# Attention, experts and a gated product in one kernel: a new order of the attention pipeline

**Trace summary.** One profiled execution on the slowest core, in us unless ns is written; L12 is line 12 of the kernel. 1 busy time (PEld: TensorE's weight loads), 2 busy tenths in 40 slices (PEclk: granted clock), 3 DMA queues, 4 the chain that ended last, 5 costly groups with the idle time before them and its releaser, 6 DMA issues.

```text
span 686.3 us, 10906 instructions
## 1 busy us (share of the span) xinstructions
PE 632.8 (92%) x3421; PEld 523.3 (76%) x3422; DVE 274.3 (40%) x609; ACT 258.6 (38%) x511; POOL 109.4 (16%) x230
## 2 busy tenths in 40 slices
PE   8788878666799999999989999999999999999995
PEld 7666656556588888888868888888888888888884
DVE  6566767663545554644652541113111113121110
ACT  2665656420644645646654521113211113111112
POOL 3014544463100000000030220000400001000002
PEclk9998998877899999999999999999999999999999
DMA  8973629105746657657494210000300000000001
GB/s 262 299 242 115 176 100 276 59 17 185 276 153 198 230 184 252 207 179 271 162 337 168 92 48 0 1 1 0 122 0 0 0 0 31 31 0 0 0 0 61
DMA packets 36027, 81.22 MB, mean 118 GB/s; under 512 B 2656, under 2 KB 14048, under 8 KB 35616
## 3 DMA queue, kind: packets, MB, share of 16 engines
q0 software_dynamic: 13296, 55.35, 23.2%
q1 hardware_dynamic: 22128, 24.49, 12.0%
q10 hardware_dynamic: 576, 1.05, 0.5%
HBM read 65.37 MB, written 15.51 MB: 118 GB/s over the span
## 4 chain that ended last, share of the span: by engine, by line
PE 80%; DMA 7%; issue 5%; ACT 3%; POOL 2%; DVE 2%; DVEq 0%; POOLq 0%; SPq 0%; ACTq 0%
PE wide L658 13%; PE wide L660 13%; PE wide L659 13%; PE bank L658 9%; PE bank L660 9%; PE bank L659 8%; PE bank L565 3%; PE bank L577 3%; DMA slot_x<-x_sorted 3%; PE wide L595 3%; DMA k_sb<-k_in 2%; PE wide L549 2%; PE wide L612 2%; PE wide L686 1%; DMA raw<-wab_in 1%
## 5 line engine op out<-in xcount | busy, mean ns | idle before, releaser
L659 PE MATMUL wide<-ffn_xT,wbuf 128*128 128x512 f32 x288 | 112.0, 389 | 0.0
L660 PE MATMUL wide<-ffn_xT,wbuf 128*128 128x512 f32 x288 | 112.0, 389 | 0.0
L658 PE MATMUL wide<-ffn_xT,wbuf 128*128 128x512 f32 x288 | 112.0, 389 | 0.0
L1200 DVE TENSOR_TENSOR prod<-wide,a_sb 128x512 f32<-128x512 f32 (+1 forms) x39 | 25.1, 649 | 194.9 <-ACT a_sb L896 194.9
L896 ACT ACTIVATE a_sb<-wide 128x512 f32<-128x512 f32 (+1 forms) x39 | 21.7, 564 | 195.3 <-PE wide L660 195.3
L1154 DVE TENSOR_TENSOR wbuf<-raw,wbuf 128x2048 f32 (+1 forms) x36 | 80.9, 2288 | 35.6 <-ACT wbuf L824 35.6
L824 ACT ACTIVATE wbuf<-raw 128x2048 f32 (+1 forms) x36 | 66.9, 1907 | 16.4 <-issue 8.7
L660 PEld LDWEIGHTS wide<-ffn_xT,wbuf 128*128 128x128 f32 x288 | 54.1, 188 | 11.3
L659 PEld LDWEIGHTS wide<-ffn_xT,wbuf 128*128 128x128 f32 x288 | 54.1, 188 | 11.3
L658 PEld LDWEIGHTS wide<-ffn_xT,wbuf 128*128 128x128 f32 x288 | 54.1, 188 | 11.1
L658 PE MATMUL wide<-wbuf,slot_xT 128*128 (+1 forms) x128 | 52.3, 408 | 5.1 <-DVE slot_xT L1161 3.0
(11 more groups left out here) (166 smaller groups left out, 1063.9 us busy)
## 6 DMA issues: line engine op xcount, KB each, us to landing
raw<-w_in POOLq DMA_DIRECT2D x16, 2048.0 KB, 9.9
raw<-wab_in POOLq DMA_DIRECT2D x3, 2048.0 KB, 9.3
k_sb<-k_in SPq DMA_DIRECT2D x12, 448.0 KB, 4.9
slot_x<-x_sorted SPq DMA_DIRECT2D x17, 257.0 KB, 2.7
y_sorted<-slot_y SPq DMA_DIRECT2D x16, 257.0 KB, 6.2
q_sb<-q_in SPq DMA_DIRECT2D x12, 256.0 KB, 3.3
v_own<-v_in SPq DMA_DIRECT2D x12, 256.0 KB, 4.3
v_win<-v_in SPq DMA_DIRECT2D x12, 192.0 KB, 3.8
```

What stands on the lines that cost most here:

```text
L658: nc.tensor.matmul(out, left[0], right[0], start=first, stop=False)
L659: nc.tensor.matmul(out, left[0], right[1], start=False, stop=False)
L660: return nc.tensor.matmul(out, left[1], right[0], start=False, stop=last)
L1200: V.tensor_tensor(prod[:, f % 2, at_], ab_ps[f % 2][1][:, at_], a_sb[:, at_], ALU.mult).then_inc(s_g, 1)
```

**Starting point.**

| what | before |
|---|---|
| median of 3 runs | 691.75 us (690.13 to 694.89) |
| the profiled execution | 688.05 us, its span 686.3 us |
| mean granted TensorE clock | 0.963 of full speed |
| PE busy | 632.8 us, 92% of the span |
| DVE busy | 274.3 us, 40% |
| ACT busy | 258.6 us, 38% |
| POOL busy | 109.4 us, 16% |
| last scatter begins to transfer; first slot of rows is in | 162.88 us; 171.6 us from the start |
| DMA | 81.22 MB, mean 118 GB/s |

**Task.**

```python
def _attn_ref(q, k, v, n_global, n_local):
    scores = scale * np.matmul(q, k.transpose(0, 1, 3, 2))
    rel = pos[:, None] - pos[None, :]
    is_global = pos[None, :] < int(n_global)
    is_local = (rel >= 0) & (rel < int(n_local))
    dist = np.where(is_global & ~is_local, float(n_local), np.abs(rel))
    scores = np.where(is_global | is_local, scores - slopes * dist, -1e9)
    a = np.exp(scores - np.max(scores, axis=-1, keepdims=True))
    return np.matmul(a / (np.sum(a, axis=-1, keepdims=True) + 1e-09), v)

def _moe_ref(x, w_gate, w_output_gate, w1, w2):        # 1536 tokens, 512, 8 experts, 1024
    logits = x @ w_gate
    e_idx = np.argmax(logits, axis=1)
    gate_w = softmax(logits)[np.arange(N), e_idx]
    eom = 1.0 / (1.0 + np.exp(-(x @ w_output_gate)))
    for e in range(E):
        mask = e_idx == e
        h = np.maximum(x[mask] @ w1[e], 0.0)
        out[mask] = gate_w[mask, None] * eom[mask, e, None] * (h @ w2[e])
    return out

def _moe2_ref(x, w_a, w_b, w_out):                     # 512 -> 1536 -> 512
    return (x @ w_a) * (x @ w_b) @ w_out
```

**Change tried.** TensorE's order within a step becomes scores, transposed probabilities, logits of the tile at lag 4, then at lag 5 the transposes of the attention output (a group of their own, `transpose_o`) and the ranks, and last the values. The choice of the expert moves from lag 5 to lag 4, with one step less in its chain, and the sum of choices is made from `cand` in one operation. ScalarE's copy of the attention output no longer waits for the transposes and the logits by one semaphore, but for `s_xt`. Numbers and gates are loaded in ScalarE's queue, so that SyncE's begins with keys and queries. The bias of all tiles but each batch's first is made by GpSimd. The first piece of weights is loaded after four heads of that bias, and the zeros of `y_sorted` after the fourth tile's placing. `first_low` comes before `place`, and its second half one tile earlier. Warming products are 8 and 4, where there were 24 and two times 12. In the diff the declarations of new semaphores and a smaller `top` are left out.

```diff
-WARM_UP = 24
+WARM_UP = 8
...
         LAG_T, LAG_PV = 1, 2
-        LAG_RDEN, LAG_OUT, LAG_CHOICE, LAG_X, LAG_RANK, LAG_FACTS, LAG_WEIGHT = 3, 4, 5, 6, 6, 7, 8
+        LAG_RDEN, LAG_OUT, LAG_X, LAG_WEIGHT = 3, 4, 5, 6
+        ALL_STEPS = STEPS + LAG_X - 1
         FIRST_PARTS = 16
...
         LOW_PARTS = 4
-        LOW_AFTER = [1, 6]
+        LOW_AFTER = [1, 5]
         def parts_at(u, first_step):
...
         def _(sp):
-            sp.dma_start(nums_i[:], nums_d).then_inc(s_small, 16)
-            sp.dma_start(wg[:], wg_d).then_inc(s_small, 16)
             def load_qk(t):
...
             for par in range(2):
-                sp.wait_ge(s_scat[par], 16 * (T // 2) + 16)
+                sp.wait_ge(s_scat[par], 16 * (T // 2))
+            sp.wait_ge(s_zero, 32)
             sp.wait_ge(s_pads[0], 16)
...
             pool.wait_ge(s_numbers, NUMBERS)
-            pool.wait_ge(s_v[0], 48)
-            load_piece(0)
-            pool.wait_ge(s_const, 7)
-            middle = (E + MAX_SLOTS) // 2
-            for par, (t0, t1) in enumerate(((E, middle), (middle, MAX_SLOTS))):
-                pool.dma_start(y_sorted[t0 * P:t1 * P, :].rearrange("(t p) n -> p t n", p=P),
-                               zeros[:].unsqueeze(1).broadcast_to([P, t1 - t0, ROW])).then_inc(s_scat[par], 16)
+            rel, col = tmp[:, 0, :], tmp[:, 1, :]
+            kept, dist, less = tmp[:, 5, :], tmp[:, 6, :], tmp[:, 7, :]
+            n_glob, n_loc = nums[:, 0:1], nums[:, 2:3]
+            G.tensor_scalar(less[:, GLOB:], rel[:, GLOB:], 0.0, None, ALU.is_ge).then_inc(s_mask, 1)
+            pool.wait_ge(s_numf, 1)
+            G.tensor_scalar(kept[:, 0:GLOB], col[:, 0:GLOB], n_glob, None, ALU.is_lt).then_inc(s_mask, 1)
+            G.tensor_scalar(kept[:, GLOB:], rel[:, GLOB:], n_loc, None, ALU.is_lt).then_inc(s_mask, 1)
+            pool.wait_ge(s_mask, 3)
+            G.tensor_tensor(kept[:, GLOB:], kept[:, GLOB:], less[:, GLOB:], ALU.mult).then_inc(s_mask, 1)
+            G.tensor_scalar(dist[:, 0:GLOB], kept[:, 0:GLOB], n_loc, None, ALU.mult).then_inc(s_mask, 1)
+            pool.wait_ge(s_mask, 5)
+            G.tensor_tensor(dist[:, GLOB:], kept[:, GLOB:], rel[:, GLOB:], ALU.mult).then_inc(s_mask, 1)
+            pool.wait_ge(s_mask, 6)
+            G.tensor_scalar(kept, kept, -1.0, -MASKED / SCALE, ALU.add, ALU.mult).then_inc(s_mask, 1)
+            pool.wait_ge(s_mask, 7)
+            for h in range(H):
+                slope = 2.0 ** (-8.0 * (h + 1) / H)
+                G.tensor_scalar(bias[:, 1, h, :], dist, -slope / SCALE, None, ALU.mult).then_inc(s_mask, 1)
+                pool.wait_ge(s_mask, 8 + h)
+                G.tensor_tensor(bias[:, 1, h, :], bias[:, 1, h, :], kept, ALU.add).then_inc(s_bias, 1)
+                if h == QUAD - 1:
+                    pool.wait_ge(s_v[1], 48)
+                    load_piece(0)
             pool.wait_ge(s_pv, PAIRS + 1)
...
                 pool.wait_ge(s_rexp, tt + 1)
+                pool.wait_ge(s_scat[par], 16 * (tt // 2))
                 G.tensor_tensor(f[:, 1, :], f[:, 1, :], c_region[:], ALU.add).then_inc(s_place, 1)
...
                     load_piece(2)
-                place(t, t % 2)
                 for m in range(2):
...
                         first_low(m, t - LOW_AFTER[m])
+                place(t, t % 2)
+                if t == 3:
+                    middle = (E + MAX_SLOTS) // 2
+                    for t0, t1 in ((E, middle), (middle, MAX_SLOTS)):
+                        pool.dma_start(y_sorted[t0 * P:t1 * P, :].rearrange("(t p) n -> p t n", p=P),
+                                       zeros[:].unsqueeze(1).broadcast_to([P, t1 - t0, ROW])).then_inc(s_zero, 16)
             send(T - 1, 1)
...
                 if t == 0:
-                    pe.wait_ge(s_small, 32)
+                    pe.wait_ge(s_small, 16)
                 pe.wait_ge(s_oc1, t + 1)
                 if t:
-                    pe.wait_ge(s_x, t)
-                if t >= 2:
-                    pe.wait_ge(s_rankc, t - 1)
-                for k in range(KD):
-                    nc.tensor.transpose(x_ps[:, k * P:(k + 1) * P], oT[:, k, :], ident[:])
+                    pe.wait_ge(s_lgc, 2 * t - 1)
+                    pe.wait_ge(s_rankc, t)
                 for c in range(PAIRS):
...
                 last.then_inc(s_lg, 1)
+            def transpose_o(t):
+                if t:
+                    pe.wait_ge(s_x, t)
+                for k in range(KD):
+                    last = nc.tensor.transpose(x_ps[:, k * P:(k + 1) * P], oT[:, k, :], ident[:])
+                last.then_inc(s_xt, 1)
             def ranks(t):
...
                 nc.tensor.matmul(rank_ps, ones_b[:], chosen_sum[:, t % 2, :], start=False, stop=True).then_inc(s_rank, 1)
-            for u in range(STEPS + LAG_RANK - 1):
+            for u in range(ALL_STEPS):
                 if u < STEPS:
                     scores(u)
-                if u < 2:
-                    keep_warm(12)
+                if u == 0:
+                    keep_warm(4)
                 if 0 <= u - LAG_T < STEPS:
                     transpose_probs(u - LAG_T)
-                if 0 <= u - LAG_PV < STEPS:
-                    values(u - LAG_PV)
                 t = tile_at(u, LAG_OUT)
...
                     logits(t)
-                t = tile_at(u, LAG_RANK)
+                t = tile_at(u, LAG_X)
                 if t is not None:
+                    transpose_o(t)
                     ranks(t)
+                if 0 <= u - LAG_PV < STEPS:
+                    values(u - LAG_PV)
             pe.wait_ge(s_choice, T)
...
         def _(act):
+            act.dma_start(nums_i[:], nums_d).then_inc(s_nums, 16)
+            act.dma_start(wg[:], wg_d).then_inc(s_small, 16)
             def exps(u, i):
...
                 if t:
-                    act.wait_ge(s_lg, t)
+                    act.wait_ge(s_xt, t)
                 nc.scalar.activation(oT[:].rearrange("p k n -> p (k n)"), o_ps[t % 2], ACT.Copy).then_inc(s_oc1, 1)
...
                 nc.scalar.activation(wbuf[:, 0, m, 0, o], raw[:, m, o], ACT.Copy).then_inc(s_first_hi[m], 1)
-            for u in range(STEPS + LAG_FACTS - 1):
+            for u in range(ALL_STEPS):
                 t = tile_at(u, LAG_OUT)
...
                     copy_probT(u - LAG_T)
-                t = tile_at(u, LAG_FACTS)
+                t = tile_at(u, LAG_X)
                 if t is not None:
...
                 dve.wait_ge(s_dch, chain[0])
+            V = nc.vector
             for h in range(H):
-                nc.vector.memset(bias[:, 0, h, 0:P], MASKED / SCALE)
+                V.memset(bias[:, 0, h, 0:P], MASKED / SCALE)
+            n_glob, n_loc = nums[:, 0:1], nums[:, 2:3]
+            rel, col = tmp[:, 0, P:COLS], tmp[:, 1, 0:P]
+            ahead, loc, glob, add, dist, out = (tmp[:, 2 + x // 2, (x % 2) * P:(x % 2) * P + P] for x in range(6))
+            near = ahead
             dve.wait_ge(s_const, 2)
-            dve.wait_ge(s_small, 32)
-            then(nc.vector.tensor_copy(nums[:], nums_i[:]))
-            n_glob, n_loc = nums[:, 0:1], nums[:, 2:3]
-            rel, col = tmp[:, 0, :], tmp[:, 1, :]
-            loc, glob, add = (tmp[:, x, P:COLS] for x in range(2, 5))
-            rel, col = rel[:, P:COLS], col[:, P:COLS]
-            then(nc.vector.tensor_scalar(loc, rel, 0.0, None, ALU.is_ge))
-            then(nc.vector.scalar_tensor_tensor(loc, rel, n_loc, loc, ALU.is_lt, ALU.mult))
-            then(nc.vector.tensor_scalar(glob, col, -float(P), n_glob, ALU.add, ALU.is_lt))
-            then(nc.vector.tensor_tensor(glob, glob, loc, ALU.is_gt))
-            then(nc.vector.tensor_tensor(add, glob, loc, ALU.add))
-            then(nc.vector.tensor_scalar(add, add, -1.0, -MASKED / SCALE, ALU.add, ALU.mult))
-            then(nc.vector.tensor_tensor(loc, loc, rel, ALU.mult))
-            then(nc.vector.scalar_tensor_tensor(loc, glob, n_loc, loc, ALU.mult, ALU.add))
-            for h in range(H):
+            then(V.tensor_scalar(ahead, rel, 0.0, None, ALU.is_ge))
+            dve.wait_ge(s_nums, 16)
+            V.tensor_copy(nums[:], nums_i[:]).then_inc(s_numf, 1)
+            dve.wait_ge(s_numf, 1)
+            then(V.scalar_tensor_tensor(loc, rel, n_loc, ahead, ALU.is_lt, ALU.mult))
+            then(V.scalar_tensor_tensor(glob, col, n_glob, loc, ALU.is_lt, ALU.is_gt))
+            V.tensor_tensor(near, loc, rel, ALU.mult).then_inc(s_dch, 1)
+            V.scalar_tensor_tensor(add, glob, -1.0, loc, ALU.add, ALU.add).then_inc(s_dch, 1)
+            chain[0] += 2
+            dve.wait_ge(s_dch, chain[0])
+            V.scalar_tensor_tensor(dist, glob, n_loc, near, ALU.mult, ALU.add).then_inc(s_dch, 1)
+            V.tensor_scalar(out, add, -MASKED / SCALE, None, ALU.mult).then_inc(s_dch, 1)
+            chain[0] += 2
+            dve.wait_ge(s_dch, chain[0])
+            def bias_of_first(h):
                 slope = 2.0 ** (-8.0 * (h + 1) / H)
```

(96 more changed lines are left out.)

**Forecast.** Three stretches of the attention stage (opening, tile loop, tail) were taken to bound the kernel where the change acts; 4 + 4 + 14 + 6 - 4 = 24 us off 691.75 gave 668 us, range 658 to 679.

**Outcome.** New time over old: 0.952, so faster.

The changed kernel takes 655.92 us (median of 4 runs, 654.03 to 656.57), beside 690.94 us of the kernel before (684.22 to 694.89): ratio 0.952, 95% interval 0.945 to 0.959. The profiled execution took 656.57 us, with a span of 654.8 us.

What follows compares the result with a forecast made beforehand.

Steps and rivals of the forecast that it cites:

- the tile loop's term: Attention's ten tiles: TensorE's 17.6 us of waits ahead of the output's transposes shrink by 14 us through the new order.
- The stall of the bf16 sum: In the tile loop, VectorE's bf16 sum of choices took 2.40 us beside GpSimd's subtraction; reading float32 counted within the 14 us.
- The opening: Start of the attention stage: 4 us from a third of the warming, 4 us more from the third tile's keys.
- less warming: Ahead of the first scores: a third of the warming ends about 5.4 us sooner, counted as 4 us.
- keys in time: At the third tile: its keys come in time once the zeros of y are gone from there, 4 us.
- the risks: Zeros delay scatters and loads, GpSimd's second bias delays tile 1, TensorE at half clock: near 695 us; slower 0.04.
- The tail: From the eleventh logits to the last scatter's transfer: earlier logits and a subtraction moved forward give 6 us.
- The zeros: Beside tiles 4 to 6, in the queue of the scatters that VectorE waits for: minus 4 us.

**Why the prediction was right in direction and too small.**

**The main cause.** TensorE had stood 17.6 us in nine waits, and 1.8 us in a tenth, ahead of the transposes of the attention output, which came together with the router's logits and had to wait until VectorE had made the rows of the tile before. With these transposes alone taken out of the logits' group and put a step later, the kernel took 669.6 us beside 692.5, 23 us less (18 to 30). The whole new order with the old opening took 661.6 beside 690.8, 29 us less. The new opening brought some 5 us on top, at the edge of what these runs resolve, and alone, in the old order, 2.5 us that are not resolved (688.3 beside 690.8).

**The step that failed: the tile loop's term.** The forecast counted the waits that go, 14 of 17.6 us, less 4 us for the zeros, so 10 us. The stretch from the first to the eleventh logits got shorter by 22.0 us, from 109.3 to 87.3. Of these 13.0 are idle time of TensorE, 3 more than counted: all 17.6 us went, and waits of 4.0 us for keys and 3.1 us for VectorE's maxima came. The other 9.1 us were not in the sum at all: that the products themselves would get faster was put at nothing. They are TensorE's own products, 772 instructions in 88.6 us before and 774 in 79.5 after, at a mean granted clock of 0.88 and 0.96 of 2.4 GHz. The trace of the kernel before showed it. After four of the waits, of 1.75, 1.90, 3.97 and 4.44 us, the next eight products of scores took 2.08 us, nearly twice the 1.13 to 1.14 us after the five others that have scores behind them, 0.95 to 1.81 us. With idle products filling this wait in the old kernel the clock went to 1.00 and the real products took 76.1 us. As an estimate from these rows, a mean clock of 0.88 in 109.3 us is 26 us at the lower of the two levels, 1.2 GHz, which costs up to 13 us, and 0.96 in 87.3 us is 7 us at that level, which costs 3.5; the difference of 9.6 us is close to the 9.1 measured. The filled kernel was slower as a whole (704.1 us beside 692.4), for its fillers lasted 3.8 us a tile where the waits were 1.8 us a tile; with seven fillers instead of 16 it gained 0.6%, 0.2 to 1.1% (681.3 beside 687.1 us by the medians). So the lower clock behind the waits and the longer products are shown; what the clock adds to the kernel's time by itself, apart from the waits, is not settled closer than that.

**The stall of the bf16 sum: wrong in cause and cure.** The forecast saw the bf16 sum of choices take 2.40 us beside GpSimd's subtraction, called it a part of TensorE's waits and let the sum read float32. A part it was: it had hit two of twelve tiles, and the waits behind them were the two longest, 3.97 and 4.44 us. But float32 is no cure. The float32 form alone, in the old kernel, gave 693.5 us beside 692.4 and stalled in three tiles. In the changed kernel the stall sits in the addition of 1e-9 to the row sums, 1.8 to 2.3 us in six tiles, each beside GpSimd's subtraction of 2.4 us. With this addition left out the kernel took 650.8 us, 5 us less than the changed one, and the reciprocal in its place took 0.19 us in every tile. With GpSimd's placing ahead of its subtraction again, the addition did not stall, and the negation of eight logits did, 1.75 to 2.36 us in six tiles (658.0 us, no resolved difference). The Trainium skill, page "SBUF — State Buffer", section "Who interferes with whom", says that a VectorE instruction with two SBUF inputs contends with a GpSimd one that reads SBUF, that `tensor_scalar` can as well, and that which of the two was issued first decides who blocks. On the first two these traces agree: two-input sums in both forms took 2.40 us, `tensor_scalar` 2.15 us, and the scores' VectorE instruction, with one input from SBUF and one from PSUM, 0.42 us all along. On the third they decide nothing: the addition started 0.26 us behind the subtraction (59.56 and 59.30 us) and the bf16 sum 0.04 us ahead of it (83.11 and 83.15), and VectorE's instruction was the one held in both.

**The opening: nearly right in size, not in its parts.** 4 us for less warming and 4 for keys in time were counted; the first logits came 7.2 us sooner (35.4 to 28.2). With the old warming put back in the changed kernel the first scores were 4.3 us later and the sixth ones on time, 656.8 us in all, so the 4 us for less warming did not reach the end. What held the opening was GpSimd's second bias, 1.6 to 1.7 us a head with two instructions, for which scores waited until 24.4 us. It was named only among the risks. With half of the heads on VectorE, the kernel that already had no addition and spread zeros took 646.7 us instead of 650.3.

**The tail: right in kind, too large.** 6 us were counted between the eleventh logits and the last scatter; it was 4.2 (18.2 to 14.0). With the subtraction in its old place the stretch took 16.6 us, so 2.6 of them are its doing.

**The zeros: right in size, with no cure.** 4 us were subtracted for the 2.8 MB of zeros that now move beside the tiles. Four steps at the zeros took 22.4 us, and 18.5 when the zeros came five tiles later: 3.9 us. Yet that kernel took 659.7 us, 4 more by the medians. A scatter issued behind the zeros took 8.8 us there, and VectorE and TensorE stood for it. In eleven pieces, without the addition, the zeros brought 650.3 us, no less than in one piece (650.8).

**Where the rest went.** The experts' stage, behind the last scatter, took 1.9 us more. The medians differ by 35.0 us and the profiles by 31.5; the execution of before that was profiled took 688.05 us, 2.9 less than its median. The loop alone gave 12 us more than was counted for it. The opening gave 0.8 less than counted, the tail 1.8 less and the experts' stage took its 1.9; that these hid 4.5 us of the loop's error is luck.

**What to carry to other kernels.**

Where TensorE idles in gaps of some microseconds, price the gap by its length and by the slower products behind it: compare the busy time of the same number of products, and the granted clock, in stretches with and without the gap. A wait for another engine's copy is best moved, by splitting the group that stands behind it, so that only the instructions that need the copy come late. A stall between two engines does not go when one instruction changes its form; see which instruction takes its place, and put into that time one that does not stall, as the reciprocal did here.

**What the runs showed of the hardware that was not expected.**

A VectorE `tensor_scalar` on 8 float32 elements a partition took 1.8 to 2.3 us instead of 0.16 while GpSimd subtracted two tiles in SBUF, and a reciprocal of the same 8 elements took 0.19 us at that place. GpSimd's subtraction took its 2.33 to 2.39 us whether VectorE's instruction stood beside it or not. Idle products brought the clock of a stretch from 0.88 to 1.00 and took 12.5 us off 88.6 us of real ones. A scatter of 128 rows issued by GpSimd behind 2.8 MB of its zeros took 8.8 us in the chain, where the last scatter of the changed kernel took 5.5.
